# The 96-row turns of q and k: fp32 transposes in place of fp32r products with ones

### What is the reference?

```python
def _attn_ref(q, k, v, tau):
    scale = 1.0 / np.sqrt(q.shape[-1])
    scores = scale * np.matmul(q, k.transpose(0, 1, 3, 2))
    thresh = np.max(scores, axis=-1, keepdims=True) - tau
    scores = np.where(scores >= thresh, scores, -1000000000.0)
    scores = scores - np.max(scores, axis=-1, keepdims=True)
    attn = np.exp(scores)
    attn = attn / (np.sum(attn, axis=-1, keepdims=True) + 1e-09)
    return np.matmul(attn, v).astype(np.float32)

# x: attention output as (2304, 512); then
h = x @ w_in                       # 512 x 2048
g = piecewise quadratic of h;      x = g @ w_out
h = x @ w2_in;  g = h - tanh(h);   out = g @ w2_out
```

### Which lines change?

The turns of q and k are issued as fp32 transposes against a 96x96 corner of the fp32 identity, where they were fp32r products with an fp32r identity. `qk_halves` is now an fp32 tensor: its rounded halves are still written as fp32r, its rests as fp32. The fp32r identity and the instruction that made it are gone.

```diff
-            qk_halves = sb(att, "qk_halves", [NB, 2, 2 * NBT, 2 * D], F32R)
-            ident_prep = sb(att, "ident_prep", [NB, NB], F32R)
+            qk_halves = sb(att, "qk_halves", [NB, 2, 2 * NBT, 2 * D])
...
-                nc.gpsimd.tensor_scalar(hi, raw, 1.0, 1.0, ALU.mult,
+                nc.gpsimd.tensor_scalar(hi.bitcast(F32R), raw, 1.0, 1.0, ALU.mult,
                                         ALU.mult).then_inc(qk_hi_done, 1)
...
-            pool.wait_ge(ident_ready, 1)
-            nc.gpsimd.tensor_scalar(ident_prep[:], ident[0:NB, 0:NB], 1.0, 1.0, ALU.mult,
-                                    ALU.mult).then_inc(ident_ready, 1)
...
-                nc.scalar.activation(qk_halves[:, which, rows, 0:D],
+                nc.scalar.activation(qk_halves[:, which, rows, 0:D].bitcast(F32R),
...
                 for t in range(3):
-
-                    last = nc.tensor.matmul(
+                    last = nc.tensor.transpose(
                         bank[:, PREP_AT + t * NB:PREP_AT + (t + 1) * NB],
-                        qk_halves[:, which, head * NBT + 3 * piece + t, :], ident_prep[:],
-                        start=True, stop=True)
+                        qk_halves[:, which, head * NBT + 3 * piece + t, :], ident[0:NB, 0:NB])
                 last.then_inc(prep_turned, 1)
...
-            pe.wait_ge(ident_ready, 2)
+            pe.wait_ge(ident_ready, 1)
```

### What does the profiler show before the change?

How to read it: one execution, slowest core, us unless ns; L and a number is a source line. 1 busy time by engine, 2 the same in 40 slices (tenths; PEclk the granted TensorE clock), 3 DMA queues, 4 the chain that set the end, 5 groups by cost and what they waited for, 6 DMA issues and landing times.

```text
span 1131.9 us, 17097 instructions
## 1 busy us (share of the span) xinstructions
PE 1107.0 (98%) x6128; PEld 940.0 (83%) x6128; DVE 647.8 (57%) x1483; ACT 429.9 (38%) x819; POOL 323.6 (29%) x380
## 2 busy tenths in 40 slices
PE   5999999999999999999999999999999999999998
PEld 5787887887768888888889999888888888899997
DVE  4888888888856555454455478743433433433432
ACT  4888888888844422223223232211111011111111
POOL 4867676767694400000000038450000000000000
PEclk9999999999999999999999999999999999999999
DMA  6343334333316000000000003110010010010001
GB/s 122 93 94 75 85 74 85 75 85 75 80 56 186 1 1 1 1 1 1 1 1 1 1 29 120 56 56 1 1 38 1 1 38 1 1 38 1 29 1 28
DMA packets 92705, 46.18 MB, mean 41 GB/s; under 512 B 58832, under 2 KB 84432, under 8 KB 92624
## 3 DMA queue, kind: packets, MB, share of 16 engines
q1 hardware_dynamic: 92624, 45.10, 16.0%
HBM read 30.93 MB, written 4.72 MB: 31 GB/s over the span
## 4 chain that ended last, share of the span: by engine, by line
PE 90%; DVE 6%; ACT 2%; issue 1%; DMA 1%; SPq 0%; ACTq 0%; DVEq 0%
PE ps_y L970 32%; PE ps_h L944 32%; PE ps_scores L839 8%; PE ps_o L923 7%; PE ps_pt L853 5%; PE ps_rem L809 3%; DVE neg_max L673 1%; DVE act_out L716 1%; DVE g_lo L729 1%; DVE g_hi L726 1%; PE ps_rem L858 1%; ACT mid L566 1%; DVE mid L713 1%; DMA k_stack<-k_stack 0%; ACT q_stack L510 0%
## 5 line engine op out<-in xcount | busy, mean ns | idle before, releaser
L944 PE MATMUL ps_h<-x_halves,w_late 128*128 128x512 f32 (+1 forms) x1440 | 316.0, 368 | 0.0
L944 PEld LDWEIGHTS ps_h<-x_halves,w_late 128*128 128x128 f32 x1440 | 263.7, 188 | 36.2
L569 ACT ACTIVATE act_out<-ps_h 128x512 f32<-128x512 f32 (+1 forms) x80 | 44.4, 555 | 330.8 <-PE ps_h L944 327.6
L970 PE MATMUL ps_y<-g_hi,w_late 128*128 128x512 f32 (+1 forms) x480 | 146.7, 368 | 2.9 <-DVE g_lo L729 2.9
L970 PE MATMUL ps_y<-w_late,g_hi 128*128 128x512 f32 x432 | 142.2, 390 | 0.0
L720 DVE TENSOR_TENSOR act_out<-ps_h,act_out 128x512 f32<-128x512 f32 (+1 forms) x80 | 51.0, 638 | 145.8 <-ACT act_out L569 145.8
L673 DVE TENSOR_REDUCE neg_max<-ps_scores 128x1 f32<-128x576 f32 x144 | 103.4, 753 | 53.9 <-PE ps_scores L839 53.8
L383 POOL TENSOR_SCALAR prob<-prob,row_inv 128x576 f32<-128x576 f32 x144 | 105.8, 745 | 75.0 <-DVE row_inv L705 71.8
L726 DVE CAST g_hi<-act_out 128x512 fp32r<-128x512 f32 (+1 forms) x160 | 74.5, 466 | 90.4 <-PE ps_y L970 87.1
L729 DVE TENSOR_TENSOR g_lo<-act_out,g_hi 128x512 fp32r<-128x512 f32 (+1 forms) x160 | 120.6, 754 | 5.5
L519 ACT ACTIVATE expd<-ps_scores,neg_max 128x576 f32<-128x576 f32 x144 | 102.0, 741 | 49.2 <-DVE neg_max L673 49.2
(11 more groups left out here) (89 smaller groups left out, 1641.9 us busy)
## 6 DMA issues: line engine op xcount, KB each, us to landing
k_stack<-k_stack SPq DMA_DIRECT2D x32, 288.0 KB, 3.9
w_raw<-in_moe_w_in_dram SPq DMA_DIRECT2D x24, 256.0 KB, 2.8
w_raw<-in_moe_w_out_dram SPq DMA_DIRECT2D x24, 256.0 KB, 3.1
out_dram<-xy SPq DMA_DIRECT2D x18, 256.0 KB, 3.1
qk_raw<-in_q_dram SPq DMA_DIRECT2D x15, 288.0 KB, 4.1
qk_raw<-in_k_dram SPq DMA_DIRECT2D x15, 288.0 KB, 4.9
v_keys<-in_v_dram SPq DMA_DIRECT2D x32, 128.0 KB, 2.2
w_raw_late<-in_moe_w_in_dram SPq DMA_DIRECT2D x8, 256.0 KB, 5.4
```

The source lines that it names most:

```text
L944: last = nc.tensor.matmul(ps_h[:, c % 2, 0:width], w_in_block(w, c, kt), x_halves[:, x, kt, 0:width], start=kt == 0 and (w, x) == (0, 0), ...
L970: last = nc.tensor.matmul(o, stays, moves, start=c == 0 and (w, g) == (0, 0), stop=c == NC - 1 and (w, g) == (1, 0))
```

### How long did it take before?

| | us |
|---|---|
| median of 3 runs | 1133.7 (1133.54 to 1134.16) |
| profiled execution, its own time | 1133.94 |
| its span in the trace | 1131.9 |
| PE busy | 1107.0 (98%) |
| DVE busy | 647.8 (57%) |
| ACT busy | 429.9 (38%) |
| POOL busy | 323.6 (29%) |
| PE, line 809 (the turns of q and k) on the chain of waits | 3% of the span |

### Did it help?

Faster: a run takes 0.83% less time than it did.

The kernel after takes 1124.92 us in the median (1123.62 to 1125.29, 4 runs) against 1133.83 us before (1133.54 to 1134.16, 4 runs): a ratio of 0.9917, 95% interval 0.9904 to 0.993, or 8.9 us less. The profiled execution of the kernel after took 1123.62 us, with a span of 1121.7 us.

A forecast was written before the change was run, and what follows sets the result against it. The prediction took TensorE to bound attention: 122 turns saving about 0.1 us each give 12 us at most, about half left after waits, 6 us. It predicted 1127.7 us, between 1121.5 and 1133.8.

The forecast's parts named there:

- TensorE sets the pace of attention: Attention, 100 to 200 us: PE busy 99.46 us of 100, so shortening a product there should show in the end time.
- a transpose is priced by its moved columns: Turns of q and k: some 0.83 ns per moved column, so 32 fewer save 27 ns, 115 becoming about 88.
- The strongest way to the other side: Turns: loading 128 weight columns sets the 115 ns, and changing to fp32r products costs some 20 ns; 1136 us, slower 0.06.
- The gain per turn: Each turn in attention: 3 x (123 - 88), about 0.1 us saved; over 122 turns 12 us at most.
- The share that reaches the end: Attention: part returns as waits for copies out of the one bank and for VectorE; about half is left, 6 us.
- the sum: Attention's turns: 122 at about 0.1 us, 12 us at most, about half left after waits, 6 us.
- The cost of 20 ns a turn: Turns: changing between transposes and fp32r products costs some 20 ns each, part of the case for 1136 us; slower 0.06.

### Why was the prediction right, and where its sizes were off?

The main cause of the 8.9 us: a turn of q and k in transpose mode no longer pays for loading 128 weight columns at the rate of an fp32r product; it pays for moving 96 columns, which is less. TensorE is full throughout attention, so nearly all of it reaches the end: from the first to the last transpose of the rest blocks the time went from 304.0 to 296.2 us. Run by run (the body is the time from the first to the last of the rest transposes, which no run changed):

| turns of q and k | weight columns | moved columns | load, median ns | body us | time us |
|---|---|---|---|---|---|
| fp32r products (before) | 128 | 96 | 192 | 304.0 | 1133.8 |
| fp32r products | 128 | 128 | 192 | 304.3 | 1134.1 |
| fp32r products | 96 | 96 | 165 | 297.3 | 1126.1 |
| fp32 transposes (after) | 128 | 96 | 140 | 296.2 | 1124.9 |
| fp32 transposes | 128 | 128 | 140 | 302.8 | 1131.2 |
| fp32 transposes | 96 | 96 | 127 | 296.1 | 1124.3 |
| fp32r transposes | 128 | 96 | 141 | 296.0 | 1124.3 |

The two runs with 96 weight columns were measured beside a kernel before of 1134.4 us, the others beside 1133.7 or 1133.8.

- That TensorE sets the pace of attention was right. It was busy for 99.46 us of 100 before and 99.27 after, and the body went from 304.0 to 296.2 us.
- That a transpose is priced by its moved columns, at about 0.83 ns each, was right for fp32, and the runs showed it: 32 moved columns more, with 32 rows more that were not tried apart, lengthened the transpose from 246 to 273 ns, 0.84 ns a column, and gave back 6.6 of the body's 7.8 us; with 32 weight columns fewer transpose and body stayed (247 ns, 296.1 us).
- The strongest way to the other side, that the load of 128 weight columns sets a transpose's price, is the rule of the product instead. With 128 moved columns the product cost the same; with 96 weight columns its load fell from 192 to 165 ns, 0.84 ns a column, and the body by 6.7 us. The prediction had never asked what bounded the product. The Trainium skill, in TensorE: Matmul & The Clock Gate, section LDWEIGHTS, prices a load by its columns alone, at about columns / 1.2 ns; the 27 ns for 32 columns agree for the fp32r product, while the whole load of 128 columns, 107 ns by an estimate from that page, measured 192. For a transpose the same 32 columns took 13 ns, half of what they took in the fp32r product.
- The gain per turn was mis-sized. The prediction took three times the distance of two products less that of two transposes, 3 x (123 - 88) = 0.105 us. Its 88 came from 115 ns for a transpose of 128 columns, taken from eight that run for 0.92 us behind a turn of products; behind a turn of transposes the same eight take 0.88, 110 ns each. So the 96-column transposes stand 82 ns apart among themselves (0.41 us for three, less 0.246 for the last, by two), even less than forecast. But the steps into and out of a turn take their own time: from the start of a turn to the start of the next group it is 0.37 us before and 0.30 after, 100 ns a transpose. Added up from start to start over the body, its 115 turns with the steps into and out of them lost 7.44 us, the transposes of probabilities behind them 2.13, and the score products took 0.81 longer. That is 8.76 us, or 0.076 us a turn.
- The share that reaches the end was mis-sized the other way. The prediction let half of the gain return as waits. Of the 8.76 us only 0.96 came back, ahead of the rest transposes, where the waits for the copies out of the one bank grew from 2.6 to 3.7 us; so the body lost 7.8. VectorE rose from 84.50 to 87.09 us of 100, but TensorE's waits for it did not grow (0.8 us before and after): what VectorE and ScalarE had to do still fitted under a full TensorE. The two errors nearly cancel, 12 us halved against 8.8 less 1.0; that the time forecast, 1127.7 us, came as near as 2.8 us to the measured 1124.9 is in part luck.
- The start was not in the sum. The profiled execution was 2.1 us ahead there; in the medians it is about 1.1 (8.9 less 7.8), an estimate that takes the body as the same in every execution. With the transposes in the loop alone and products in the eight turns ahead of it the kernel took 1125.17 us, 0.25 above the full change: the turns ahead of the loop are worth little. Each became 0.16 us shorter (0.64 to 0.48), but the wait for the DMA copy of `k_stack` behind them grew from 3.3 to 3.9 us. By the second group of scores the profiled execution was 0.9 us ahead (19.09 against 19.96 us), with TensorE at its slow rate in both kernels. The other 1.2 us fell in the stretch in which the rate rose in the kernel after and not yet in the kernel before; when it rises differs from run to run, and what that is worth in the medians was not separated.
- The cost of 20 ns a turn for changing between transposes and fp32r products, the other half of the way to a slower time, had no row behind it, and the runs showed a saving in its place. Behind a turn of fp32r products the eight fp32 transposes of probabilities took 0.92 us, behind a turn of fp32 transposes 0.88; added up over the body that is 2.13 us, of which the score products, 0.81 us longer in all, gave back less than half. With the data left in fp32r and only the mode changed, the turn took 0.27 us in place of 0.30 and the eight transposes behind it still 0.91; the kernel took 1124.33 us, as fast as the full change. So the step from fp32r to fp32 costs something, but to the time the type made no difference: the mode did. The Trainium skill, in Perfetto Trace Analysis, section Transposes, asks for the transpose operation wherever a product only transposes; this run agrees, with 9.4 us for the mode alone.

### What carries over to other kernels?

A short product can be priced by its weight load, and then cutting what it moves gains nothing: the fp32r products here cost the same with 96 and with 128 moved columns, and less with 96 weight columns in place of 128. Ask of each short product which of the two bounds it, by changing one width at a time. A layout change that TensorE makes with an identity belonged in transpose mode here, in fp32 as in fp32r; the load there was half as dear per column, and in fp32 the moved columns decided. Before discounting a gain for waits, look at how full the engines beside the pacing one are: with VectorE at 84.50 and ScalarE at 82.37 us of 100, all but 1.0 of 8.8 us went through.

### What did the hardware show that was not expected?

- The load of a transpose costs 0.41 ns a weight column (140 to 127 ns for 32 columns fewer), that of an fp32r product 0.84 (192 to 165 ns).
- At the slow rate of the start, a turn took 0.64 us as three products and 0.48 as three fp32 transposes, but with fp32r data and identity a transposed turn took 0.37 to 0.38 us, and at the later rate 0.27 against 0.30 us. A turn is thus a little cheaper in fp32r than in fp32, but the eight fp32 transposes behind it take 0.91 us in place of 0.88, and the body is as long (296.0 and 296.2 us). Why was not tried.
- The length of a transpose's group depends on what ran ahead of it: the same eight transposes of probabilities took 0.92 us behind fp32r products and 0.88 behind fp32 transposes.
- Eight score products took 2.25 us early in the launch and 1.30 later, while the granted clock of the stretches of the kernels before and after read 1.00 throughout. In the run with wide transposes the stretch of 15 to 17 us, which eight score products fill at 2.24 us, read 0.50, the lower of the two levels (1.2 of 2.4 GHz); 17 to 19 us read 0.64, a mean of the two, and 19 to 21 us 1.00, with 1.30 us for eight score products. So in that run the slow rate is the lower level; the rows of the other two read 1.00 beside the same 2.25 us, and can miss it: the lengths of products, not that column alone, show when the rate rises.
